# Products of ones in TensorE's early waits, and one expert matrix in four transfers

**Profile.** How to read it: one execution, slowest core, us unless ns; L and a number is a source line. 1 busy time by engine, 2 the same in 40 slices (tenths; PEclk the granted TensorE clock), 3 DMA queues, 4 the chain that set the end, 5 groups by cost and what they waited for, 6 DMA issues and landing times. The chain is left out here.

```text
span 703.0 us, 14111 instructions
## 1 busy us (share of the span) xinstructions
PE 674.3 (96%) x5174; PEld 591.0 (84%) x5174; DVE 491.9 (70%) x967; ACT 357.7 (51%) x784; POOL 253.4 (36%) x231
## 2 busy tenths in 40 slices
PE   5899999999999999999999999999999979999994
PEld 4866888888888888889888888888888969899894
DVE  5797878876877786886786686688688455365361
ACT  4555576555565565565456556545453153443440
POOL 5221343444352453353353444245453321221221
PEclk8799999999999999999999999999999999999998
DMA  9735131152143232133115114011667799999940
GB/s 276 229 98 160 40 92 52 38 99 75 39 115 84 74 75 62 49 89 76 38 47 128 38 39 136 2 27 36 239 210 255 240 364 348 354 337 352 352 163 2
DMA packets 62836, 97.20 MB, mean 138 GB/s; under 512 B 23014, under 2 KB 27110, under 8 KB 62768
## 3 DMA queue, kind: packets, MB, share of 16 engines
q1 hardware_dynamic: 59152, 91.01, 42.2%
q0 software_dynamic: 3168, 4.51, 2.1%
q10 hardware_dynamic: 448, 0.79, 0.4%
HBM read 84.97 MB, written 13.73 MB: 140 GB/s over the span
## 5 line engine op out<-in xcount | busy, mean ns | idle before, releaser
L1606 POOL TENSOR_TENSOR q_sb<-n_sb,r_sb 128x512 f32<-128x512 f32 x72 | 94.3, 1310 | 278.2 <-ACT r_sb L928 163.8
L666 PE MATMUL Y<-wout_hi,g_hi 128*128 128x512 f32 x272 | 111.2, 409 | 3.0 <-ACT g_hi L934 2.7
L638 PE MATMUL H<-x_hi,win_hi 128*128 128x256 f32 x384 | 112.2, 292 | 1.9 <-DVE x_lo L1126 1.9
L638 PE MATMUL H<-x_lo,win_hi 128*128 128x256 f32 x384 | 108.6, 283 | 0.0
L638 PE MATMUL H<-x_hi,win_lo 128*128 128x256 f32 x384 | 108.5, 282 | 0.0
L666 PE MATMUL Y<-wout_lo,g_hi 128*128 128x512 f32 x272 | 107.4, 395 | 0.0
L1612 POOL TENSOR_TENSOR g_lo<-g_sb,g_hi 128x512 fp32r<-128x512 f32 x68 | 88.2, 1298 | 2.3 <-ACT g_hi L934 1.9
L770 PEld LDWEIGHTS H<-xT,w 128*128 128x128 f32 x768 | 87.6, 192 | 1.0
L770 PE MATMUL H<-xT,w 128*128 128x128 f32 x768 | 88.0, 275 | 0.0
L638 PEld LDWEIGHTS H<-x_hi,win_hi 128*128 128x128 f32 x384 | 73.1, 190 | 6.6 <-issue 3.6
L666 PE MATMUL Y<-wout_hi,g_lo 128*128 128x512 f32 x272 | 75.6, 399 | 0.0
(11 more groups left out here) (210 smaller groups left out, 1411.8 us busy)
## 6 DMA issues: line engine op xcount, KB each, us to landing
w<-moe_w SPq DMA_DIRECT2D x23, 2048.0 KB, 11.1
kT<-k_T SPq DMA_DIRECT2D x32, 256.0 KB, 3.1
vw<-v_w SPq DMA_DIRECT2D x32, 256.0 KB, 3.0
y_rows<-ytile SPq DMA_DIRECT2D x36, 128.2 KB
out_rows<-ytile SPq DMA_DIRECT2D x36, 128.0 KB
win<-moe_w_in SPq DMA_DIRECT2D x8, 512.0 KB, 8.6
qbd<-q_T SPq DMA_DIRECT2D x64, 64.0 KB, 2.6
wout<-moe_w_out SPq DMA_DIRECT2D x8, 512.0 KB, 8.3
```

What stands on the lines that cost most here:

```text
L638: last = nc.tensor.matmul(HM3[J % 3][:, f, :], wt[:, j, d, f * P:(f + 1) * P], xt[:, c % 2, d, :], start=(n == 0), stop=(n == 3 * DB - 1))
L666: last = nc.tensor.matmul(Y[t][:, :], gt[:, J % 2, lo:lo + P], wt[:, 2 * j + f, :], start=(j == 0 and f == 0 and wt is wout_hi and gt is g ...
L1606: nc.gpsimd.tensor_tensor(q_sb[:, :], n_sb[:, J % 2, :], r_sb[:, J % 2, :], ALU.mult).then_inc(q_ok, 1)
```

**Old kernel.**

| What | Value |
|---|---|
| Time, median of 3 runs (lowest to highest) | 703.58 us (703.08 to 705.07) |
| Profiled execution: its own time, its span | 704.61 us, 703.0 us |
| PE busy over the span | 674.3 us (96%) |
| DVE, ACT, POOL busy | 70%, 51%, 36% |
| TensorE's granted clock, 5 to 10 us | 1.00 |
| 10 to 15 us | 0.74 |
| 15 to 25 us | 0.50 |
| 25 to 30 us | 0.90 |
| DMA share and rate, 556 to 568 us | 1.02 to 1.08, 380 to 410 GB/s |
| PE busy, 564 to 568 us | 0.11 us of 4.00 us |
| w2t: issue to landing | 11.0 us |

**Task.**

```python
scores = np.where(mask, scale * np.matmul(q, k.transpose(0, 1, 3, 2)), -1e9)  # window of 64, causal
attn = np.exp(scores - scores.max(-1, keepdims=True))
attn = attn / (attn.sum(-1, keepdims=True) + 1e-9)
x = np.matmul(attn, v)                         # 4 x 8 heads x 576 x 64 -> 2304 x 512
h = x @ w_in                                   # 512 x 2048
g = h * np.tanh(np.where(h > 20.0, h, np.log1p(np.exp(np.minimum(h, 20.0)))))
x = g @ w_out                                  # 2048 x 512
out = x.copy()                                 # then, for the tokens with x @ w_skip > 0:
h = np.maximum(xc[mask] @ w1[e], 0.0)          # w1: 8 x 512 x 1024, e = argmax of x @ w_gate
y[mask] = gate_w[mask, None] * (h @ w2[e])     # w2: 8 x 1024 x 512
out[do_compute] = xc + y
```

**Patch.**

`keep_warm(n)` issues n products of a 128x128 bf16 tile of ones with itself into a PSUM bank that nobody reads before it is overwritten. In all 84 of them stand ahead of and between the steps of the first chunk's attention, the last 24 just ahead of `up(0)`. The ones are written by VectorE first, where GpSimd did it later. Block 2's w2 is loaded in four transfers with a semaphore each; ScalarE and VectorE wait for each quarter, and for this block the two `relu` halves are moved in between the quarters.

```diff
...
         zeros = sem("zeros")
+        ones_ok = sem("ones_ok")
         consts = sem("consts")
         wrt_in = sem("wrt_in")
         att_in = [sem("att_in0"), sem("att_in1")]
...
         econst0 = sem("econst0")
         w1_in = [sem("w1_in0"), sem("w1_in1")]
         w2_in = [sem("w2_in0"), sem("w2_in1")]
-        w2t_in = sem("w2t_in")
+        w2t_in = [sem(f"w2t_in{k}") for k in range(4)]
         w2hi_ok = sem("w2hi_ok")
         w2lo_ok = sem("w2lo_ok")
         hThi_ok = [sem("hThi0_ok"), sem("hThi1_ok")]
...
         def w2_there(eng, b, bh, slot_):
             if third(b):
-                eng.wait_ge(w2t_in, 16)
+                eng.wait_ge(w2t_in[0], 16)
             elif slot_ % 2 == 0 and not (isinstance(b, int) and b == 0):
                 eng.wait_ge(w2_in[0], loaded(bh, slot_) - 16)
             else:
...
             def load_w2t(e):
                 e2 = w2_dram[bass.ds(e, 1), :, :].rearrange("o (f p) n -> p (o f) n", p=P)
-                sp.dma_start(w2t[:, :].rearrange("p (f n) -> p f n", f=EFB), e2).then_inc(w2t_in, 16)
+                to = w2t[:, :].rearrange("p (f n) -> p f n", f=EFB)
+                for k in range(4):
+                    f = slice(2 * k, 2 * k + 2)
+                    sp.dma_start(to[:, f, :], e2[:, f, :]).then_inc(w2t_in[k], 16)
             def load_block(b, bh, slot_):
                 e = sp.value_load(eid_i[0:1, bass.ds(b, 1)], min_val=0, max_val=NE - 1)
...
                                                 pT0[0:W, b % 2, r, hp], start=True, stop=True)
                 last.then_inc(pv_ok, 1)
+            def keep_warm(n):
+
+                for _ in range(n):
+                    nc.tensor.matmul(H[1][:, 0:P], ones[:, :], ones[:, :], start=True, stop=True)
+
             def scores(A, b):
                 G = A * 4 + b
                 pe.wait_ge(att_in[b % 2], 64 * (G // 2 - 2) + 64)
...
                 if f1 == EFB:
                     last.then_inc(bz_ok, 1)
+            pe.wait_ge(ones_ok, 1)
+            keep_warm(28)
             scores_first(0)
             scores_first(1)
             scores_first(2)
             scores_first(3)
+            keep_warm(8)
             probs_T_first(0)
+            keep_warm(12)
             probs_T_first(1)
+            keep_warm(8)
             weigh_v_first(0)
             probs_T_first(2)
+            keep_warm(4)
             scores(1, 0)
             weigh_v_first(1)
             probs_T_first(3)
             weigh_v_first(2)
             weigh_v_first(3)
+            keep_warm(24)
             up(0)
             probs_T(1, 0)
             up(1)
...
             def split_w2(b, bh, slot_, k):
                 par = slot_ % 2
+                if k > 0 and third(b):
+                    act.wait_ge(w2t_in[k], 16)
                 if k == 0:
                     w2_there(act, b, bh, slot_)
                     if isinstance(b, int) and b == 0:
...
             nblk = act.value_load(cbi_i[0:1, NV - 1:NV], min_val=NE, max_val=NBLK)
             def expert_block(b, bh, slot_):
-                for k in range(4):
-                    split_w2(b, bh, slot_, k)
-                for half in range(2):
-                    expert_relu(b, half)
+                if third(b):
+                    split_w2(b, bh, slot_, 0)
+                    split_w2(b, bh, slot_, 1)
+                    split_w2(b, bh, slot_, 2)
+                    expert_relu(b, 0)
+                    split_w2(b, bh, slot_, 3)
+                    expert_relu(b, 1)
+                else:
+                    for k in range(4):
+                        split_w2(b, bh, slot_, k)
+                    for half in range(2):
+                        expert_relu(b, half)
                 rows_T_out(b + 1, slot_ + 1)
             blocks(act, nblk, expert_block)
...
                     pick_third()
                     rest_of_w2(1, 1, 0)
+            nc.vector.memset(ones[:, :], 1.0).then_inc(ones_ok, 1)
             nc.vector.memset(two[:, :], 2.0)
             nc.vector.memset(eps[:, :], 1e-9)
             nc.vector.memset(go[:, :], 0.0).then_inc(rstep, 1)
...
             nblk = dve.value_load(cbi_i[0:1, NV - 1:NV], min_val=NE, max_val=NBLK)
             def expert_block(b, bh, slot_):
-                for k in range(4):
-                    rest_of_w2(b, slot_, k)
-                for half in range(2):
-                    rest_of_relu(b, half)
+                if third(b):
+                    rest_of_w2(b, slot_, 0)
+                    rest_of_w2(b, slot_, 1)
+                    rest_of_relu(b, 0)
+                    rest_of_w2(b, slot_, 2)
+                    rest_of_w2(b, slot_, 3)
+                    rest_of_relu(b, 1)
+                else:
+                    for k in range(4):
+                        rest_of_w2(b, slot_, k)
+                    for half in range(2):
+                        rest_of_relu(b, half)
                 gate_rows(b, bh, slot_)
             blocks(dve, nblk, expert_block)
...
             pool.sem_inc(consts, 1)
             step(nc.gpsimd.memset(qbd[:, :, :, :], 0.0))
             pool.sem_inc(zeros, 1)
-            step(nc.gpsimd.memset(ones[:, :], 1.0))
+            pool.wait_ge(ones_ok, 1)
             step(keep(before[:, :], ones[:, :], ALU.is_gt, 0, 1, -1, 0.0))
             step(number(nextrow[:, :], [[NTOK, NE]], 0, 0))
             step(number(ecap[:, :], [[NTOK, NE]], 0, 0))
```

**Forecast.** The prediction took TensorE, busy 96% of the span, to bound the kernel. It summed 3.0 us in the opening and 5.0 us in block 2 to 8.0 us less, forecasting 695.5 us, range 692.5 to 699.5.

**Outcome.** Run time went down by 0.77%.

| | Before | After |
|---|---|---|
| Time, median (lowest to highest) | 703.58 us (703.03 to 705.07) | 698.75 us (695.61 to 699.99), 5 runs |
| Ratio, 95% interval | | 0.9923 (0.9896 to 0.9949): 5.4 us less (3.6 to 7.3) |
| Profiled execution: time, span | 704.61, 703.0 us | 698.75, 697.2 us |
| TensorE's mean granted clock in it | 0.985 | 0.988 |
| First feed-forward product starts | 22.02 us | 23.65 us |

Read downwards, the table says where the 5.8 us of the two spans lie: 0.26 us up to the experts, 6.38 us in blocks 1 and 2 (32.73 us became 26.35), and 0.82 us given back in block 3 (13.19 us became 14.01). From block 4 on both kernels take the same time. The two rows at the first product of block 2, before and after, divide the 6.38 us: 0.44 us lie in block 1, 5.94 us in block 2 (19.08 us became 13.14).

A forecast was written before the change was run, and what follows sets the result against it.

The forecast's parts named there:

- That TensorE bounds the kernel, so that a wait removed there reaches the end: Whole kernel: TensorE is busy 96% of the span, so shortening its path reaches the end unless another engine fills the gap.
- That three quarters of w2 are cast before the last lands, and block 2 ends at 570.0 us: Expert block 2: with split w2, the second product follows the first at about 563.8 us; block ends 5.5 us sooner.
- That the gain of block 2 is not given back, as the DMA engines have time to spare per block: After block 2: a later block's 4 MB take 10.7 of TensorE's 13.1 us, so the 5.0 us gain should stay.
- quarters that might land together: Block 2: if the four transfers land almost together, the gain is 3.9 us in place of 5.5; 5.0 was taken.
- That the ones hold the clock and bring 3.0 us: Opening: full clock saves 1.7 us in the first feed-forward product and 1.5 us from 12.7 to 20 us; sum 3.0 us.
- were taken to fit into a wait: Opening: the products of ones fit into TensorE's waits, at a cost of perhaps 0.2 us.
- That later loads of weights move with TensorE: After the opening: later weight transfers are released by TensorE's own products and move with it; no separate size given.
- forecast sum of 8.0 us: Whole kernel: 3.0 us from the opening and 5.0 us from block 2.

**Why the prediction was right in its direction, and what it missed.**

**Main cause.** The kernel became 5.4 us faster (interval 3.6 to 7.3), and the main cause is expert block 2: its second product no longer waits for the whole of w2. TensorE waited 4.13 us there, then ran 3.3 us of that product at half clock; after the change it waits 0 us and takes 6.08 us to block 3 in place of 7.64. Block 2 as a whole takes 13.14 us, where it took 19.08. With the block 2 change alone and no ones the kernel took 700.51 us, 3.1 us less than before (1.8 to 4.4), and its profiled span was 4.5 us shorter; with the ones alone it took 1.5 us less (0.2 to 2.7). Together that is 4.6 us, the 5.4 us within the intervals. Either half of the block 2 change was enough for most of it: four transfers in the old order of casts took 3.5 us less (2.0 to 5.1), one transfer in the new order 4.0 us less (2.9 to 5.1).

**That TensorE bounds the kernel, so that a wait removed there reaches the end: right.** From expert block 4 on the kernels before and after run at the same pace, and the 5.8 us by which block 4 starts sooner are the 5.8 us of the spans.

**That three quarters of w2 are cast before the last lands, and block 2 ends at 570.0 us: right.** It ended at 568.9 us, 0.7 us of the difference having been won ahead of block 2. All four quarters had been cast by 561.1 us, 1.7 us before they were wanted.

**That the gain of block 2 is not given back, as the DMA engines have time to spare per block: right only in the long run.** The estimate compared 10.7 us of load per block with 13.1 us of products, which is the steady state. Here block 3's w2, issued at 555.94 us, shared the DMA engines with the rest of block 2's w2 and with block 3's w1, and took 14.9 us: ScalarE waited for it until 570.8 us, TensorE 0.65 us, and block 3 took 0.8 us longer. In the kernel with the block 2 change alone it was 1.9 us. The size came out right all the same, 5.0 us forecast and 5.1 us found: 5.5 us less 0.5 for quarters that might land together were forecast, 5.94 us less 0.82 given back in block 3 were measured. That these two misses cancelled is luck.

**That the ones hold the clock and bring 3.0 us: the step that failed.** They brought 0.3 us up to the expert stage in the profiled execution, which had the lowest mean clock of the five (0.988). Two others had 0.996 and 0.997 and took 697.18 and 695.61 us; without ones no execution of any kernel here had more than 0.995. So in some executions the ones seem to have held the clock, but no trace of one exists. Three things were missed:

- The ones were spread over the gaps as the old trace showed them, and one gap grew. TensorE had 4 ones ahead of the second chunk's first scores, then waited 2.39 us for the load of v, where it had waited 0.38 us: TensorE came to it 0.9 us sooner, and v 1.1 us later. The granted clock went from 1.00 to 0.50. With 40 ones in that gap it stayed at 1.00, the expert stage started 3.2 us sooner than before in the profiled execution, and the full clock was seen to be worth 4.0 us between 14 and 27 us.
- The ones have a cost that no engine's busy time shows: they bring the loading of code forward. With narrow ones the load of v took 8.1 to 8.8 us in four traces out of four, without ones 6.6 us in three and at most 7.1 us in the fourth (issued at 7.02 us, used at 14.12). In the first four a packet of the instruction queue runs between 10 and 13 us, with 4.2% of 16 engines over 2 us, which is 1.3 us of one engine; in the others none comes before 20 us. With the same columns of ones in 30 wide instructions in place of 120, the packet moved to 15 to 16 us, v took 6.8 us, and the kernel took 696.25 us, 7.5 us less than before (5.7 to 9.4). Other loads agree. One of w_in, issued at 7.5 to 7.7 us, took 9.1 to 9.8 us with narrow ones, 7.8 with wide ones and 7.5 to 8.0 without; one of w_out, issued at 9.6 to 10.2 us and so under way at either packet, took 10.3 to 10.5, 10.0, and 8.5 to 8.9 us. But the load of k, issued 0.6 us ahead of v, was slowed less: 6.9 to 7.3 us with narrow ones and 6.6 without. The Trainium skill, "DMA: Bandwidth & Descriptors", section "Why a DMA increments its semaphore by 16 and not by 1", says that a transfer counts as landed only when each engine that it runs on has finished. It would follow that one engine held up for 1.3 us delays the whole of v; that it was this engine's share that came last is argued, not shown.
- The 24 ones just ahead of the first feed-forward product were taken to fit into a wait. At the low clock they took 2.74 us and ended at 23.65 us, while that product's last input was ready at 23.03 us: they cost 0.6 us.

**That later loads of weights move with TensorE: right for their issue, and in one trace wrong for their landing.** With 40 narrow ones and no block 2 change TensorE was 1.5 us ahead at 25 us and level with the kernel before at 61 us: four transfers of w_out were issued 1.8 us sooner and took 9.0 us in place of 7.1.

So the forecast of 695.5 us was 3 us too low, with block 2 sized right and the opening overvalued by 2.7 us in the profiled execution. Its range (692.5 to 699.5) held the median of 698.75 us by its width, not by its mechanism in the opening; one of the five executions lay above it. What came nearest to the forecast sum of 8.0 us was a kernel that fills the one gap and issues the ones in few instructions (7.5 us).

**What stays open.** With 40 narrow ones the executions fall into two groups 4 us apart (696.4 to 697.3, and 700.6 to 702.5 us) while the profiled one belongs to the first. Candidates seen in other traces are the landing of the w_out slices (6.6 to 9.0 us) and a late gather of token rows (2.0 us of TensorE's time in block 7, ahead of block 8's rows, in the kernel with the changed kernel's ones alone); no trace of the second group exists.

**What to carry to other kernels.**

Look first for a wait that ends on one large load which is then worked on in pieces: load it in the same pieces, or put the consumer's other inputs ahead of the last piece; either was enough for most of the gain here, and it also saved the clock's fall behind the wait. Fillers that keep TensorE's clock must cover the longest gap that a late load can open, not the gap of one trace, and they are better few and wide: here 30 wide ones did what 120 narrow ones did, and the load of v took 6.8 us in place of 8.5. After moving one wait, expect the next load in the queue to become the limit for a block or two.

**What the runs showed of the hardware that was not expected.**

- Instructions that nobody waits for can delay data: 84 to 120 small products brought a packet of code forward from after 20 us to 10 to 13 us, and a 256 KB load in flight took 8.1 to 8.8 us in place of 6.6. With the packet at 15 to 16 us that load took 6.8 us, and a 512 KB load then in flight 10.0 us in place of 8.5.
- In the expert stage a wait of 2.30 us left the clock at 1.00 afterwards, waits of 3.61 and 4.13 us were followed by 0.50, after 4.13 us for the products from 568.7 to 572 us. In the opening the clock fell with or after waits of 2.25 and 2.39 us, and in the kernel before between 12 and 13 us, where no wait since 9.14 us was longer than 0.90 us. So the length of one wait does not tell whether the clock falls.
- The profile can give the granted clock as 1.00 while products run at the low rate: in the first microseconds 28 products of ones took 3.17 us, 0.113 us each, and 40 of the same at full clock 2.40 us, 0.060 each.
- The clock explains only part of the spread. The kernel with 40 narrow ones had mean clocks of 0.992 to 0.997 and times from 696.35 to 702.45 us.
